# Gate and value projections as two rows of a seven-product block product, in tiles of 500 tokens

**Profiler page.** One profiled execution on the slowest core, in us unless ns is written; L12 is line 12 of the kernel. 1 busy time (PEld: TensorE's weight loads), 2 busy tenths in 40 slices (PEclk: granted clock), 3 DMA queues, 4 the chain that ended last, 5 costly groups with the idle time before them and its releaser, 6 DMA issues.

```text
span 1222.8 us, 21012 instructions
## 1 busy us (share of the span) xinstructions
PE 1212.5 (99%) x7368; PEld 1137.1 (93%) x7368; DVE 760.5 (62%) x1175; ACT 682.4 (56%) x1183; POOL 202.6 (17%) x232
## 2 busy tenths in 40 slices
PE   8999999999999999999999999999999999999997
PEld 5679999999999999999999999999999999999997
DVE  5777445444555445544554357778787778787776
ACT  3465334343344334343344357887787788778776
POOL 7575111103321333123120000000000000000000
PEclk9999999999999999999999999999999999999999
DMA  9763000000110111102000050000000000000000
GB/s 303 248 231 130 8 14 14 14 1 21 51 52 9 43 51 51 43 9 82 0 0 1 1 228 15 18 18 18 2 17 17 0 17 17 17 0 17 17 18 18
DMA packets 25984, 55.85 MB, mean 46 GB/s; under 512 B 2256, under 2 KB 17744, under 8 KB 25040
## 3 DMA queue, kind: packets, MB, share of 16 engines
q1 hardware_dynamic: 25936, 55.24, 12.9%
HBM read 35.44 MB, written 19.79 MB: 45 GB/s over the span
## 4 chain that ended last, share of the span: by engine, by line
PE 91%; POOL 4%; issue 2%; DVE 1%; DMA 1%; ACT 1%; SPq 0%; DVEq 0%; POOLq 0%; ACTq 0%
PE bank L475 23%; PE bank L474 23%; PE bank L476 23%; PE bank L618 6%; PE bank L619 6%; PE bank L617 6%; PE bank L459 2%; POOL spec L1102 2%; POOL f L1095 1%; DMA f<-filt 1%; PE bank L615 1%; PE bank L448 0%; ACT right L768 0%; DVE right L973 0%; PE bank L438 0%
## 5 line engine op out<-in xcount | busy, mean ns | idle before, releaser
L675 ACT ACTIVATE act<-bank 128x376 f32<-128x376 f32 x192 | 93.0, 484 | 357.8 <-PE bank L476 357.4
L939 DVE TENSOR_TENSOR h<-bank,act 128x376 f32<-128x376 f32 x192 | 104.5, 545 | 298.9 <-PE bank L476 290.6
L782 ACT CAST rt_hi<-right 128x750 fp32r<-128x750 f32 (+1 forms) x192 | 177.6, 931 | 80.5 <-DVE right L980 46.4
L988 DVE TENSOR_TENSOR rt_lo<-right,rt_hi 128x750 fp32r<-128x750 f32 (+1 forms) x192 | 204.7, 1072 | 25.4 <-ACT rt_hi L782 22.2
L618 PE MATMUL bank<-rt_lo,out_both 128*128 128x250 f32 (+1 forms) x588 | 164.7, 280 | 0.0
L619 PE MATMUL bank<-rt_hi,out_both 128*128 128x250 f32 (+1 forms) x588 | 163.9, 279 | 0.0
L617 PE MATMUL bank<-rt_hi,out_both 128*128 128x250 f32 (+1 forms) x552 | 154.4, 280 | 0.0
L475 PE MATMUL bank<-xn_lo,in_hi 128*128 128x500 f32 (+1 forms) x384 | 149.8, 390 | 0.0
L476 PE MATMUL bank<-xn_hi,in_lo 128*128 128x500 f32 (+1 forms) x384 | 149.4, 389 | 0.0
L474 PE MATMUL bank<-xn_hi,in_hi 128*128 128x500 f32 (+1 forms) x384 | 149.2, 388 | 0.0
L474 PE MATMUL bank<-xn_hi,gate_hi 128*128 128x376 f32 x384 | 131.3, 342 | 0.0
(11 more groups left out here) (109 smaller groups left out, 2357.2 us busy)
## 6 DMA issues: line engine op xcount, KB each, us to landing
out_both<-wrec SPq DMA_DIRECT2D x7, 896.0 KB, 6.8
x_ring<-x SPq DMA_DIRECT2D x16, 384.0 KB, 5.2
f<-filt SPq DMA_DIRECT2D x8, 768.0 KB, 9.5
by_j<-w_b SPq DMA_DIRECT2D x4, 1536.0 KB, 6.4
z_ring<-by_j SPq DMA_DIRECT2D x32, 192.0 KB, 2.7
out<-staged SPq DMA_DIRECT2D x20, 250.0 KB, 2.0
wrec<-prep_lo SPq DMA_DIRECT2D x8, 448.0 KB, 3.3
wrec<-prep_hi SPq DMA_DIRECT2D x8, 448.0 KB, 3.9
```

Of the source, the lines that this page charges most:

```text
L675: nc.scalar.activation(act[:, c % 2], bank[2 * (c % 2)][:, 0:TILE], ACT.Silu).then_inc(silu_done, 1)
L782: nc.scalar.copy(rt_hi[p % 2][:, a0:a1, 0:h], right[p % 2][:, a0 + 1:a1 + 1, 0:h]).then_inc((rh1_done, rh2_done)[part], 1)
L939: nc.vector.tensor_tensor(h[:, c % 2], bank[2 * (c % 2) + 1][:, 0:TILE], act[:, c % 2], ALU.mult).then_inc(hmul_done, 1)
L988: op = nc.vector.tensor_tensor(rt_lo[p % 2][:, a0:a1, 0:h], right[p % 2][:, a0 + 1:a1 + 1, 0:h], rt_hi[p % 2][:, a0:a1, 0:h].bitcast(F32), ...
```

**Timings so far.**

| | before |
|---|---|
| time, median of 3 (lowest to highest) | 1226.08 us (1224.9 to 1228.24) |
| span of the profiled execution | 1222.8 us |
| TensorE matmul busy | 1212.5 us (99%) |
| VectorE / ScalarE / GpSimd busy | 760.5 / 682.4 / 202.6 us |
| share of the chain that ended last | PE 91%, POOL 4%, issue 2% |
| DMA traffic | 55.85 MB |

**Task.**

```python
X = rfft(x, axis=1); x1 = irfft(X * (filt_r + 1j * filt_i), n=3008, axis=1)   # 2 x 3008 tokens, 256 channels
x1 = x1.reshape(6016, 256)
xn = x1 / sqrt(mean(x1 * x1, -1) + 1e-6) * rms_g
g, val = xn @ w_gate, xn @ w_val                 # 256 -> 1536 each
x2 = (g * sigmoid(g) * val) @ w_out              # 1536 -> 256
r = maximum(x2 @ w_in, 0)                        # 256 -> 2048
out = (s * r * r + b) @ w_out2                   # 2048 -> 256
```

**Change tried.** The first part works in 12 tiles of 500 tokens (two of 508), as the second does. The two 128-channel halves of the input, the two token halves of a tile, and gate and value of a chunk form a 2x2 by 2x2 block product. It is done with seven block products, not eight, from four sums of weight blocks and four differences of input blocks. Chunks go in pairs, each product of both chunks into the two halves of one bank; 12 tiles of 6 pairs are 72 steps. Partial sums are kept by ScalarE and added by VectorE.

```diff
-TILE = 376
-TILES = TOKENS // TILE
+PAIRS1 = C1 // 2
+STEPS = TILES2 * PAIRS1
+FACTORS1 = {1: (A11C, B11C), 2: (A12C, B21C), 3: (S4C, B22C), 4: (A22C, T4C), 5: (S1C, T1C), 6: (S2C, T2C), 7: (S3C, T3C)}
...
+            def blocks(n, g, done, ready):
+                t, j = divmod(g, PAIRS1)
+                left, rt = FACTORS1[n]
+                pe.wait_ge(xl_done, 4 * t + ready)
+                b = g % 2 if n in (1, 6, 7, 4) else 2 if n == 2 else 3
+                w = half2(t)
+                for u in range(2):
+                    c = 2 * j + u
+                    mm = split_product(bank[b][:, 256 * u:256 * u + w], gv_hi[:, c, left], gv_lo[:, c, left],
+                                       xn_hi[t % 2][:, rt, 0:w], xn_lo[t % 2][:, rt, 0:w], n in (1, 2, 5) and u == 0, u == 1, True)
+                mm.then_inc(done, 1)
...
+            for g in range(2, STEPS):
+                t, j = divmod(g, PAIRS1)
+                open1(g)          # products 1, 2
+                seventh(g - 1)    # waits for kept2
+                down(g - 2, 0, 0)
+                down(g - 2, 0, 1)
+                if j == 1 and t + 1 < TILES2:
+                    sums(t + 1)
+                close1(g - 1)     # product 4 waits for kept3, product 3 for c22_done
+                down(g - 2, 1, 0)
+                sixth(g)          # waits for kept1
+                fifth(g)          # waits for c12_done of g - 1
+                down(g - 2, 1, 1)
+                if run_at(g):
+                    step4(*run_at(g))
```

ScalarE and VectorE make, for each step:

```diff
+            for g in range(2, STEPS):                     # ScalarE
+                keep1(g)                                  # h <- bank of product 1
+                if run_at(g - 1):
+                    copy_y(*run_at(g - 1))
+                keep3(g - 1)                              # c22 <- bank after product 7
+                silu(g, 0)
+                if j == 1 and t + 1 < TILES2:
+                    root(t + 1)
...
+                high(g - 1, 0)
+                silu(g - 1, 1)
+                keep2(g)                                  # h <- bank after product 6
+                high(g - 1, 1)
+                if t and j == 1:
+                    out1(t - 1)
```

```diff
+                sp.dma_start(mid[t, :, k, cols], staged[t % 2][:, k, cols]).then_inc(mid_out[t % 2], 16)
+                sp.dma_start(yin[par][:, :, cols], mid[bass.ds(t, 1)]...[:, :, cols]).then_inc(yin_in[par], 16)
+                sp.dma_start(in2[p][:]..., wrec1[p]...).then_inc(in2_in[p], 16)
+            def gv_mix(j, n):
+                nc.vector.tensor_tensor(gv_raw[:, units, out], gv_raw[:, units, x0], gv_raw[:, units, x1], op).then_inc(gv_mixed, 1)
```

More of the change, by code:

```diff
@@ L180, in build @@
[L180 to L184, removed]
+            [OFF_GH + 6 * n * KB for n in range(3)] + [OFF_Y + 3008, OFF_Y + 4 * SEQ + 3008, OFF_ST, OFF_PR, OFF_GL + 35 * KB])]
+        w_fft = [at("w_b0", [P, HALVES, NJ, P], F32, OFF_DN), at("w_b1", [P, HALVES, NJ, P], F32, OFF_GH + 18 * KB)]
@@ new lines, in build, with of_xn @@
+        gv_raw = at("gv_raw", [P, C1, 7, P], F32, OFF_GL)
+        gv_lo = at("gv_lo", [P, C1, 7, P], F32R, OFF_GL)
+        down_hi = at("down_hi", [P, C1 * DIM], F32R, OFF_DN)
+        down_raw = at("down_raw", [P, C1 * DIM], F32, OFF_DN + 12 * KB)
+        down_lo = at("down_lo", [P, C1 * DIM], F32R, OFF_DN + 12 * KB)
+        def of_xn(name, shape, dt, off):
+            return [at(f"{name}{i}", shape, dt, OFF_XN + 14 * HB * i + off) for i in range(2)]
+        xn_hi = of_xn("xn_hi", [P, 7, MAX2], F32R, 0)
@@ new lines, in build @@
+        xn_lo = of_xn("xn_lo", [P, 7, MAX2], F32R, 7 * HB)
+        xn_mix = of_xn("xn_mix", [P, 7, MAX2], F32, 7 * HB)
+        sq = of_xn("sq", [P, HALVES, 2 * MAX2], F32, 0)
+        ss_hi = of_xn("ss_hi", [P, 2 * MAX2], F32R, 4 * HB)
+        ss_lo = of_xn("ss_lo", [P, 2 * MAX2], F32R, 7 * HB)
+        rms = of_xn("rms", [P, 2 * MAX2], F32, 9 * HB)
+        h = [at(f"h{i}", [P, 2, 2, MAX2], F32, OFF_H + 4 * HB * i) for i in range(3)]
+        h_lo = [at(f"h_lo{i}", [P, 2, 2, MAX2], F32R, OFF_H + 4 * HB * i) for i in range(3)]
@@ L186, in build @@
+        rt_lo = [at("rt_lo0", [P, BLOCKS2, MAX2], F32R, OFF_Y + 16 * HB), at("rt_lo1", [P, BLOCKS2, MAX2], F32R, OFF_DN + 7 * KB)]
+        rec_at = [OFF_GL + (12 + 7 * p) * KB for p in range(3)] + [OFF_GH + 20 * KB, OFF_GH + 27 * KB, OFF_GL + 33 * KB, OFF_GH + 34 * KB, OFF_DN]
+        out2_both = [at(f"out2_both{p}", [P, 2, BLOCKS2, P], F32R, off) for p, off in enumerate(rec_at)]
+        out2_lo, out2_hi = ([both[:, k] for both in out2_both] for k in range(2))
         o = OFF_C
@@ L229, in build, with run_index, run_at, runs_for @@
         block = ctx.enter_context(nc.Block())
[L231 to L249, removed]
+        def run_index(s, half):
+            return RUN_ORDER.index((s, half))
+        def run_at(g):
+            t, j = divmod(g, PAIRS1)
+            i = j if t else j - 2
+            return (RUNS_AT[t][i // 2], i % 2) if 0 <= i < 2 * len(RUNS_AT[t]) else None
+        def runs_for(t):
+            return -(-first2(t + 1) // RUN)
+        def ring(t):
+            first = first2(t) % SEQ
+            return slice(first, first + 2 * half2(t))
         def second_pairs(eng, body):
@@ L320, in _ @@
                 load_f(q)
+                if q >= 5:
+                    load_gv(q - 5)
             load_x(8)
+            store_w(0, 0)
+            sp.dma_start(consts[:], small).then_inc(consts_in, 16)
             load_x(9)
-            store_w(0, 0)
+            for s in range(2):
+                load_z(s, 0)
             load_x(10)
-            sp.dma_start(consts[:], small).then_inc(consts_in, 16)
+            load_gv(3)
+            store_w(0, 1)
             load_x(11)
-            sp.wait_ge(w_stored[0][0], 16)
@@ new lines, in store_rec @@
+            def store_rec(n):
+                p = n // 2
+                sp.wait_ge(prep_done, 6 * p + (6 if n % 2 else 2))
+                for k, part in enumerate((prep_lo, prep_hi)):
+                    if n % 2:
+                        sp.dma_start(wrec[p, :, k], part[:].bitcast(F32).rearrange("p b c -> p (b c)")).then_inc(rec_out, 16)
+                    else:
+                        sp.dma_start(wrec1[p, :, k], part[:, 0:4].bitcast(F32).rearrange("p b c -> p (b c)")).then_inc(rec_out, 16)
@@ new lines, in load_in2 @@
+            def load_in2(p):
+                sp.dma_start(in2[p][:].bitcast(F32).rearrange("p l k e c -> p (l k e c)"),
+                             wrec1[p].rearrange("p l c -> p (l c)")).then_inc(in2_in[p], 16)
+            def load_rec(p):
+                sp.dma_start(out2_both[p][:].bitcast(F32).rearrange("p k b c -> p (k b c)"),
+                             wrec[p].rearrange("p k c -> p (k c)")).then_inc(rec_in[p], 16)
+            for t in range(TILES2):
+                for s in RUNS_AT[t]:
+                    for half in range(HALVES):
+                        if s > 3:
+                            load_z(s, half)
+                if 1 <= t <= PAIRS2:
+                    load_raw(2 * t - 2)
+                if t:
+                    store_mid(t - 1)
+                if 1 <= t <= PAIRS2:
+                    store_rec(2 * t - 2)
+                    load_raw(2 * t - 1)
+                    store_rec(2 * t - 1)
@@ L396, in _ @@
+            first = (TILES2 - 1) * PAIRS1
+            sp.wait_ge(m3, first)
+            load_mid(0, 0)
+            sp.wait_ge(rec_out, 32 * JOBS)
+            sp.wait_ge(m3, first + 3)
+            for p in range(PAIRS2):
+                load_in2(p)
             load_rec(0)
-            sp.wait_ge(down_mm, TILES * C1 - C1 + 3)
+            sp.wait_ge(m3, first + 4)
             load_rec(1)
-            sp.wait_ge(down_mm, TILES * C1)
-            for p in range(2, PAIRS2):
-                load_rec(p)
+            load_rec(3)
@@ L403, in store @@
+            sp.wait_ge(m3, first + 5)
+            load_rec(2)
+            load_rec(4)
+            sp.wait_ge(m3, first + 6)
+            load_rec(5)
+            load_rec(6)
+            sp.wait_ge(down_mm, 4 * STEPS)
+            load_rec(7)
+            store_mid(TILES2 - 1)
+            for i in range(2):
+                sp.wait_ge(mid_out[i], 16 * HALVES * (TILES2 // 2))
             def store(t, par, last):
+                if not last:
+                    load_mid(t + 1, 1 - par)
                 for half in range(HALVES):
@@ L494, in down @@
-            def down(t, par, c):
-                q = t * C1 + c
-                pe.wait_ge(hl_done, q + 1)
-                if is0(t):
-                    pe.wait_ge(w1d_lo, -(-(c + 1) * DIM // PIECE1))
-                if c == 0 and not (isinstance(t, int) and t == 0):
-                    pe.wait_ge(y1_act, t)
-                    pe.wait_ge(y1_dve, t)
-                for k in range(HALVES):
-                    mm = split_product(bank[4 + k][:, 0:TILE], down_hi[:, c * DIM + k * P:c * DIM + (k + 1) * P],
```

(186 more changed lines are left out.)

869 lines of the change are left out of this document (431 added, 438 removed).

**Predicted.** The prediction took TensorE's matmul starts to bound the kernel: 1226 us less 48 us of matmuls plus 10 us of waits and handover gave 1188 us, range 1177 to 1206.

**After the run.** The kernel now needs 0.79% less time.

| | before | after |
|---|---|---|
| time, median of 4 (lowest to highest) | 1227.16 us (1224.9 to 1228.34) | 1217.77 us (1213.9 to 1219.88) |
| ratio to before, 95% interval | | 0.9921 (0.99 to 0.9943) |
| profiled execution | span 1222.8 us | time 1213.9 us, span 1212.1 us |
| VectorE / ScalarE / GpSimd busy | 760.5 / 682.4 / 202.6 us | 937.1 / 814.8 / 277.8 us |

What follows compares the result with a forecast made beforehand.

Steps and rivals of the forecast that it cites:

- all waits of TensorE: Whole kernel: 10 us allowed, made of 4 us within steps, 5 us after the transform and 1 us at the handover.
- TensorE bounds it: First part: TensorE is busy for all 100 us between 500 and 600 us, so matmul starts set the time.
- the matmul term: First part: 16 tiles of 12 chunks at 597 us become 72 steps of 7.63 us, 549 us, taking away 48 us.
- the waits in the steps: Steps of the first part: products 4 and 3 wait for copies and sums, 3 and 5 share a bank; 4 us allowed.
- VectorE's load: Each step of the first part: VectorE's added passes, normalising and mixing come near 6.7 of 7.63 us and still fit.
- the first steps after the transform: Start of the first part: no down matmuls fill gaps there; 5 us allowed.
- the handover to the second part: Between first and second part: the handover through DRAM; 1 us allowed.
- The slower side: Every step: engines wait for each other, 0.8 us a product cycle, 58 us over 72 steps, 1242 us; slower chance 0.07.

**Why the prediction was wrong.**

**What happened.** The seven products saved what they promised in TensorE time, 46 to 47 us by the distances of matmul starts. The prediction allowed 10 us for all waits of TensorE that the extra work on VectorE, ScalarE and GpSimd would bring; they came to 34 us, so the kernel gained only 9 us (ratio 0.9921). Two causes make nearly all of it: 19.2 us at the seam between the transform and the first part, where VectorE's queue holds the first tile's work in front of the transform's last products, and 12.5 us once in every tile, where a busy GpSimd slows VectorE. The second is shown by one experiment: with GpSimd's squares left out from the third tile on and nothing else changed, the kernel took 1203.5 us, 14 us less. Of the first only parts are shown.

**Right: TensorE bounds it, and the matmul term.** The forecast took 48 us from the starts of three shapes; 46 to 47 came. With one product made twice, 50.5 us of matmuls more, the profiled span grew by 47.3 us, and the longer steps had taken in 7.2 us of the waits, so the steady part does go by matmul starts.

**The step that failed: the waits in the steps.** The prediction summed VectorE's load to 6.7 of 7.63 us a step (88%), found that it still fits, and allowed 4 us for waits. They took 12.5 us. The load was not the error: from 500 to 600 us VectorE was busy for 79.41 of 100 us, less than summed. The sum was an average, and the wait comes in one step of a tile: there GpSimd runs for 5.8 us without a pause, and three VectorE passes with two SBUF inputs take 1.7 us each, not 0.68. I had seen the slowed row (0.68 us for 376 elements) and spread it over the whole tile. ScalarE's square root and table loads, in the same step, are not the cause: without them the nine waits kept their 9.2 us to the digit.

**The larger miss in us: the first steps after the transform.** Allowed 5 us, measured 19.2, of which about 12 us are waits and 5.5 us slower starts at the lower clock. The prediction said that no down matmuls fill the gaps there. It did not ask what each engine's queue holds at that place. The larger first tile needs two runs of tokens, and in TensorE's program its sum stands one group of the transform later, at 83.8 us (76.4 before). The reciprocal, normalising, mixing and splitting behind it, 9.3 us on VectorE, stand in front of the transform's last products, where before they stood between the products of earlier groups. TensorE waits 2.6 and 4.5 us and runs at the lower clock behind them. What the runs showed of the parts: without the weights' sums and splits 5 to 7 us less; with the first tile's reciprocal and normalising cut to 8 columns, alone, nothing, since ScalarE's high split still stood behind a copy that waited for TensorE; with both of these and GpSimd's squares from the third tile on left out 1195.1 us; with the order at the seam changed besides 1192.2 us, and the 3.0 us wait for the transform's last products gone.

**Mis-sized, small: the handover to the second part.** Allowed 1 us, measured 1.9.

**The side that was not taken.** The slower side (0.8 us of wait in every product cycle, 1242 us) did not come: waits of that size came once in a tile, not in each of 72 steps.

**What stays open.** With all of it out and the order changed, the seam still loses 8 to 10 us against the kernel before, and what makes this rest was not tried; the waits for the first split (3.5 us) and for the second tile's square sum (1.3 us) are parts of it. The omissions leave work out, so they show what the work costs in its place, not that a correct kernel can be rid of it.

**What to carry to other kernels.**

When a change trades TensorE time for work on other engines, the matmul term can be read from starts to a microsecond, but the room on the other engines has to be read step by step: take the step in which all the once-a-tile work lands, give VectorE's passes with two SBUF inputs their length beside a busy GpSimd, and see what stands last before TensorE. A seam has its own bill: list each engine's queue in program order there, and ask which last piece of the old stage stands behind which first piece of the new one. Before shortening one piece of a chain, look how long the next piece waited for it: where it had waited 0.57 us, 4.7 us off the piece brought 0.7, because another engine's queue held the next piece at almost the same time.

**What the runs showed that I had not expected.**

- Even a very short VectorE pass with two SBUF inputs is slowed beside GpSimd: two passes of 8 columns took 1.81 us beside two GpSimd passes of 1.1 us each, 0.36 us in the kernel without GpSimd's weight splits. Passes with one input in PSUM kept 0.68 us. GpSimd is slowed too: its sum of squares took 1.56 us there, 1.26 us at the seam.
- The granted clock fell to 0.50 at the seam, where TensorE had been busy for 1.66 of 5 us, and the distance of starts went from 0.12 to 0.21 us. By the Trainium skill (TensorE: Matmul & The Clock Gate, Part 1) the array has two clocks, 1.2 GHz when idle and 2.4 GHz when busy; the rows agree with both levels.
- The same code reaches the end of the transform at different times. The last transform matmuls before the first product started at 88.1 us in the kernel after, and at 91 to 92 us in three of the experiments that had not touched the transform. The third group of the transform started at 19.6 us there and at 22.6 to 23.6 us here. The difference goes with the rate of the DMA: from 15 to 25 us the DMA engines were fully busy (share 1.0) in all profiled executions, but moved 353 GB/s in the kernel after and 265 to 274 GB/s in these three. Why the rate differs is open. The executions of one kernel spread by some 3 to 6 us, so differences of 3 us need the interval or the waits of the trace.
